# An order of loads on SyncE's queue in a kernel of attention, experts and a gated product

### Which function is being tuned?

```python
# 16 (batch, head) rows, S = 576, D = 64, float32
scores = scale * q @ k.T
cum  = np.cumsum(np.maximum(s, 0), axis=-1)
bias = -(cum[:, :, :, None] - cum[:, :, None, :])
scores = np.where(causal, -1e9, scores + np.minimum(bias, 0))
attn = softmax(scores)                      # sum + 1e-9 in the denominator
x = (attn @ v)                              # as 1152 x 512
# 8 experts, 512 -> 1024 -> 512, P from 8 rounds of row and column scaling of exp(x @ w_gate)
for e in range(8): out += P[:, e:e+1] * (np.maximum(x @ w1[e], 0) @ w2[e])
# gated product, 512 -> 1536 -> 512
result = ((out @ w_a) * (out @ w_b)) @ w_out
```

### What was edited?

SyncE's queue gets queries and keys three pairs ahead instead of two, ahead of bias rows and values of earlier pairs; the second weight unit is issued in the sixth turn of the loop instead of the fourth. ScalarE copies unit 0 before it copies the high part of the keys. VectorE takes the low part of the tails of queries and keys after four `biased` steps instead of before them, for pairs 1 to 6.

```diff
@@ SyncE
         load_tails(0)
         load_rows(1)
+        load_qk(2)
+        load_tails(1)
         for p in range(PAIRS):
-            if p + 2 < PAIRS:
-                load_qk(p + 2)
-            if p == 0:
-                load_tails(1)
-            if p in (1, 3):
-                load_unit(p // 2, p // 2, w1f[0, :, :, 0, p // 2, :], w1f[0, :, :, 1, p // 2, :])
+            if p + 3 < PAIRS:
+                load_qk(p + 3)
+            if p == 1:
+                load_unit(0, 0, w1f[0, :, :, 0, 0, :], w1f[0, :, :, 1, 0, :])
             if p == 2:
                 sp.dma_start(wgf[:, :, :], w_gate.rearrange("(c p) e -> p c e", p=PART)).then_inc(gate_loaded, DMA)
             if p + 2 < PAIRS:
                 load_bias(p + 2)
             if p + 1 < PAIRS:
                 load_v(p + 1)
+            if p == 5:
+                load_unit(1, 1, w1f[0, :, :, 0, 1, :], w1f[0, :, :, 1, 1, :])
@@ ScalarE
                 copy_pT(k - 1, 6)
+                copy_pT(k - 1, 0)
                 high_qk(k + 1, 1)
-                copy_pT(k - 1, 0)
@@ VectorE
         for k in range(-1, PAIRS):
             scale_x(k - 2, 1)
             scale_x(k - 2, 0)
-            low_qk(k, 2)
+            if not 0 < k < PAIRS - 1:
+                low_qk(k, 2)
             if k == PAIRS - 1:
                 copy_pT(k - 1, 5)
             biased(k, 0, 1)
@@
             if 0 < k < PAIRS - 1:
                 biased(k, 1, 0)
+                low_qk(k, 2)
                 copy_pT(k - 1, 5)
```

### What did one profiled run look like?

One profiled execution on the slowest core, in us unless ns is written; L12 is line 12 of the kernel. 1 busy time (PEld: TensorE's weight loads), 2 busy tenths in 40 slices (PEclk: granted clock), 3 DMA queues, 4 the chain that ended last, 5 costly groups with the idle time before them and its releaser, 6 DMA issues. The chain is left out here.

```text
span 1074.7 us, 19198 instructions
## 1 busy us (share of the span) xinstructions
PE 1067.4 (99%) x6687; PEld 965.1 (90%) x6687; DVE 710.7 (66%) x1497; ACT 423.7 (39%) x984; POOL 361.5 (34%) x493
## 2 busy tenths in 40 slices
PE   9999999999999999999999999999999999999999
PEld 7878989989898998989899898989989899898997
DVE  8879876666465665646566564756656687586682
ACT  6888536234161423425142341514234434132220
POOL 3776604223040422304032230403224285154420
PEclk9999999999999999999999999999999999999999
DMA  8772111211111111211112121111212002102002
GB/s 186 189 179 71 60 40 40 61 40 57 42 39 39 39 59 39 59 39 39 39 39 59 39 59 39 39 39 39 59 41 59 24 22 75 40 21 78 22 1 88
DMA packets 93429, 60.04 MB, mean 56 GB/s; under 512 B 32928, under 2 KB 79776, under 8 KB 93376
## 3 DMA queue, kind: packets, MB, share of 16 engines
q1 hardware_dynamic: 92144, 59.02, 19.6%
q10 hardware_dynamic: 1232, 0.33, 0.2%
HBM read 56.94 MB, written 2.40 MB: 55 GB/s over the span
## 5 line engine op out<-in xcount | busy, mean ns | idle before, releaser
L802 POOL TENSOR_TENSOR hl<-kept_c,hh 128x320 fp32r<-128x320 f32 (+1 forms) x128 | 104.9, 820 | 525.1 <-ACT kept_c L1003 525.1
L2105 PE MATMUL bank<-w2h,hh 128*128 128x512 f32 x680 | 266.2, 392 | 0.0
L2107 PE MATMUL bank<-w2h,hl 128*128 128x512 f32 x680 | 264.8, 389 | 0.0
L2106 PE MATMUL bank<-w2l,hh 128*128 128x512 f32 x680 | 264.8, 389 | 0.0
L1577 DVE SCALAR_TENSOR_TENSOR acc<-bank,P,acc 128x512 f32<-128x512 f32 x135 | 101.4, 751 | 196.0 <-PE bank L2107 196.0
L1949 PE MATMUL bank<-xh,w1h 128*128 128x320 f32 (+1 forms) x704 | 210.0, 298 | 0.7 <-DVE kept_c L1394 0.6
L1394 DVE TENSOR_TENSOR kept_c<-bank,kept_c 128x256 f32<-128x256 f32 (+1 forms) x440 | 184.0, 454 | 38.9 <-PE bank L1951 35.0
L1951 PE MATMUL bank<-xh,w1l 128*128 128x320 f32 (+1 forms) x704 | 208.3, 296 | 0.0
L1950 PE MATMUL bank<-xl,w1h 128*128 128x320 f32 (+1 forms) x704 | 208.3, 296 | 0.0
L1001 ACT ACTIVATE hh<-kept_c 128x256 fp32r<-128x256 f32 (+1 forms) x256 | 113.2, 443 | 156.8 <-DVE kept_c L1394 156.8
L901 ACT ACTIVATE kept_one<-bank 128x256 f32<-128x256 f32 (+1 forms) x88 | 34.6, 394 | 322.6 <-PE bank L1951 322.5
(11 more groups left out here) (162 smaller groups left out, 1428.9 us busy)
## 6 DMA issues: line engine op xcount, KB each, us to landing
raw<-in_moe_w SPq DMA_DIRECT2D x32, 512.0 KB, 3.5
raw<-in_moe_w SPq DMA_DIRECT2D x32, 256.0 KB, 2.7
raw<-in_moe_w SPq DMA_DIRECT2D x64, 128.0 KB, 2.7
bias<-cum_dram SPq DMA_DIRECT2D x14, 256.0 KB, 3.7
raw<-in_moe_w_a SPq DMA_DIRECT2D x12, 256.0 KB, 2.9
raw<-in_moe_w_b SPq DMA_DIRECT2D x24, 128.0 KB, 3.0
raw<-in_moe_w_out SPq DMA_DIRECT2D x6, 512.0 KB, 3.6
bias_tail<-cum_dram SPq DMA_DIRECT2D x16, 144.0 KB, 4.3
```

The source lines that it names most:

```text
L802: pool.tensor_tensor(hl[:, 3 - place, columns(b, s)], src[:, 0:width(s)], hh[:, place, columns(b, s)].bitcast(F32), ALU.subtract).then_inc ...
L2105: pe.matmul(bank, hh[:, place, at], w2h[:, place, :], start=(nth == 0), stop=False)
L2106: pe.matmul(bank, hh[:, place, at], w2l[:, place, :], start=False, stop=False)
L2107: ins = pe.matmul(bank, hl[:, 3 - place, at], w2h[:, place, :], start=False, stop=(nth == 3))
```

### How fast was the old version?

| what | value |
|---|---|
| median of 3 runs | 1075.67 us (1075.44 to 1079.41) |
| profiled execution, its own time | 1076.51 us |
| profiled execution, span | 1074.7 us |
| PE busy, share of the span | 1067.4 us, 99% |
| DVE, ACT, POOL busy, share of the span | 66%, 39%, 34% |
| granted TensorE clock, mean | 1.00 |

### What was expected?

Attention alone changes: no engine is full, its period a ring of TensorE, ScalarE and VectorE with short waits, and loads must keep up. Terms -1.2 - 0.5 + 0.8 + 0.3 = -0.6 us; forecast 1075.0 us, range 1072.0 to 1078.0.

### What happened to the run time?

The edit hardly moved the run time (+0.19%).

The changed kernel takes 1077.76 us (median of 22 runs, 1076.95 to 1079.49), the kernel before 1075.66 us in the same series (22 runs). The ratio is 1.0019 with a 95% interval of 1.0013 to 1.0024: slower by 2.1 us, a small loss but clear of the noise. The profiled execution took 1078.05 us with a span of 1076.2 us; the kernel before had 1076.51 us and 1074.7 us.

The account below looks back on a forecast made before the run.

Parts of the forecast that it names:

- a gain of 1.2 us from a long period: Attention, pair 5 to pair 6: with the second weight unit later and keys earlier, 11.94 us falls to 10.70, 1.2 us gained.
- 0.3 us for the bias of pair 3: Attention, SyncE's queue: pair 3's bias, behind the first weight unit as well, may partly lose as much again; 0.3 us lost.
- 0.8 us for the bias of pair 2: Attention: issues put ahead move pair 2's mask from 23.34 to 27.0 us, later than VectorE wants it; about 0.8 us lost.
- 0.5 us gained by copying unit 0 sooner: ScalarE's copy of unit 0: removes up to 1.1 us of weight-load waits in six waits; half counted, 0.5 us gained.
- nothing for moving the low part of the tails: VectorE, each period: frees a 0.5 us wait for ScalarE, but TensorE finishes the scores at about that moment; nothing counted.
- The way to the other side: Attention: bias rows late in every period, 0.7 us in six periods, less the gains, giving 1078 us; no separate chance given.

### Why was the prediction wrong?

The main cause of the 2.1 us is the order on SyncE's queue: with that order alone the kernel took 1078.45 us (ratio 1.0023, 1.0014 to 1.0032), while with VectorE's part alone it took 1075.75 us (ratio 1.0001). The bias rows of pair 3 now stand behind six more issues, the queries and keys of pair 4, and SyncE began with them 3.4 us later (31.77 us instead of 28.38). The six issues alone take 3.4 us; the wait ahead of them, for the period of pair 2 to begin, is 0.6 us. The last load of the bias rows was issued at 33.2 us and landed at 38.8 us. GpSimd's mask on them, which had started 0.85 us before the period's first scaling on VectorE and without a wait, started 2.09 us after it. The period of that pair took 12.96 us where it took 10.70. With the bias of pair 3 and its weight unit put ahead of those queries again, this period took 10.71 us, but the next became 11.79 us, and the time was 1076.74 us (ratio 1.0011, 1.0002 to 1.0020): the lateness moves along the queue with the order, from one pair to the next.

Point by point:

- The prediction read a gain of 1.2 us from a long period of the kernel before (11.94 us against 10.70 by VectorE's splits of the tails; 12.06 us by its scalings), laid it to the second weight unit and expected the change to remove it. This step failed. Two kernels, one with SyncE's queue wholly as before and one with only that unit moved, both had this period at 10.85 and 10.84 us and took 1075.75 and 1075.69 us, the time of before. The long period was in the profiled execution only: that one ran 1076.51 us, 0.85 us above the median. So there was nothing to gain for the median. The period of the changed kernel is short too (10.60 us), and against a clean one of 10.85 us the gain there is 0.25 us.
- It counted 0.3 us for the bias of pair 3. This is the term that was most mis-sized: the period lost 2.26 us. Its lateness was priced as a part of what it counted for pair 2, a wait of VectorE for the mask. GpSimd's queue behind the mask was left out, where 2.9 us of mixing the first weight unit stand between the first mask and the tail queries, the last mask and the reciprocals. With the mixing moved behind those, the next scaling came 9.82 us after the mask instead of 10.87 us: about 1.05 us for what queued behind the mixing and 1.2 us for the late bias itself, so that even the bias alone cost four times the term. The split is read from traces; the medians moved by 0.5 us only. The Trainium skill, "Perfetto Trace Analysis", section "Tensor Engine Instruction (MATMUL, LD_WEIGHTS)", states that GpSimd, like ScalarE and VectorE, takes its instructions strictly first in, first out. The trace agrees: the tail queries started at 43.8 us, right behind the mixing, although they need nothing of it.
- It counted 0.8 us for the bias of pair 2, with the mask starting at 27.0 us. The mask started at 26.95 us and VectorE waited 1.03 us, then 0.20 us. The period grew by 0.38 us only; the rest was taken up by waits that were in the period anyway. The direction was right and the cost about half of what was counted.
- It counted 0.5 us gained by copying unit 0 sooner. TensorE's weight loads had waited 0.2 us for ScalarE in each of six periods. Afterwards two such waits are listed (1.04 and 0.42 us), both where TensorE also waits for GpSimd's reciprocals. VectorE's idle time ahead of the scaling fell from 0.89 to 0.58 us; with SyncE's part alone and with VectorE's part alone it stayed at 0.88 us. The period of pair 5 shows a gain of 0.25 us: 10.60 us against 10.84 to 10.86 in three kernels without this part. That of pair 6 shows none: 10.96 us, and 10.86 with SyncE's part alone. No run tried this part alone, so its share of the time is open.
- It counted nothing for moving the low part of the tails. That held: alone it made no difference. The wait for ScalarE that it removed (0.50 us) came back as a wait of 0.58 us for TensorE's scores.
- The way to the other side that it named was bias rows late in every period, ending at 1078 us. The time came near (1077.76 us), but not for that reason: of the five periods of pairs 2 to 6, one lost 2.26 us, one 0.38 us, and the sum over clean ones was 56.56 - 54.14 = 2.4 us. The bias rows of the pairs after had slack that the estimate denied them: the mask of pair 4 waited 1.64 us for its DMA, and the period took 10.95 us against 10.91.

In the queue itself the change bought earliness for queries and keys and paid with later bias rows. SyncE waited 1.1 us between 12 and 80 us before, and 7.9 us after, of which 5.9 us are queries and keys waiting for their buffer; but 5.3 us of these lie behind the bias rows of pair 3, so the waiting is less of a cause than the issues put ahead. The Trainium skill, "Perfetto Trace Analysis", section "DMA Instruction — HWDGE (DVE, Sync)", puts the wait for semaphores in the issuing sequencer, ahead of the descriptors. The trace agrees: the queries of pair 4 began at 26.59 us, after the wait of 0.6 us, and the loads behind them only after that.

### What carries over to other kernels?

On an in-order queue, a load that is needed later, or that still waits for its buffer, should not stand ahead of one whose buffer is already free and whose user is nearer. Count for it the wait and also the time of the issues themselves, here 3.4 us for six: rank loads by when their wait ends and by the slack of who reads them. Price a late input by all that queues behind its first reader on that engine, not by the reader's wait alone. And before a long stretch in a profile is booked as a gain, look whether that execution was longer than the median, and by as much as the stretch; the same holds for a short stretch that is booked as the effect of an experiment.

### What did the runs show of the hardware?

The same queue of loads landed differently from one execution to the next: the mask of pair 5 waited 2.43 us for its DMA in the kernel before and not at all in an execution with the same queue of loads and only VectorE's order changed. Six issues of queries and keys took SyncE 3.4 us, so about 0.57 us each. Loads of bias rows took 3.3 to 6.1 us from issue to landing in the changed kernel, between 15 and 85 us.

With the first weight unit issued last in its turn, TensorE waited 2.06 us in the middle of attention, and its granted clock, 1.00 until then, was 0.61 on average over the next 5 us and 0.70 over the 5 us after that, so part of that time ran at 1.2 instead of 2.4 GHz. The period took 16.33 us in that execution, and the runs of that kernel spread over 4.3 us (1076.85 to 1081.18), where those of the changed kernel spread over 2.5 us (1076.95 to 1079.49, 22 runs). The changed kernel's slowest run had a mean granted clock of 0.998 too; its other 21 had 1.000.
